# First phase of a fused attention and MLP kernel: block totals in PSUM for the key scaling, another engine for part of the query scaling, another order of loads

## The diff under test

Six things change, all for batch 0. In levels 3, 4 and 5 the keys are scaled with totals (of 4, 8 and 16 tokens) that ScalarE has copied to free PSUM banks. The even queries' first scaling moves from GpSimd to VectorE, as does the scaling of queries in levels 6 and 7 (first_queries). VectorE computes all of group 0's totals, and half of group 1's, before the first takes, and alpha is loaded before the keys. The copies of Ad's blocks into A move ahead of level 6, on both engines. The low parts of w1 are made by VectorE, spread over the last steps. Pieces 3 to 5 of w1 are loaded to a buffer of their own without waiting, and the first three pieces of w2 are loaded ahead of the next group's attention inputs.

```diff
--- before.py
+++ after.py
@@ -200,9 +200,11 @@
 
 LAST_STEPS = [(g, n) for n in range(MASKED, STEPS) for g in range(GROUPS)]
 
-SPLITS = {(1, MASKED): [0], (0, LEVELS - 1): [1], (1, LEVELS - 1): [2], (0, T_STEP): [3], (1, T_STEP): [4],
-          (0, KV_STEP): [5]}
-SPLIT_V = {(1, LEVELS - 1): 0, (0, KV_STEP): 1, (1, KV_STEP): 2}
+HIGH1 = {(1, MASKED): [0], (0, LEVELS - 1): [1], (1, T_STEP): [2, 3], (1, KV_STEP): [4, 5]}
+LOW1 = {(0, LEVELS - 1): [0], (1, LEVELS - 1): [1], (0, AV_STEP): [2], (1, AV_STEP): [3], (0, AV_STEP + 1): [4],
+        (1, AV_STEP + 1): [5]}
+SPLIT_V = {(1, LEVELS - 1): [0, 1], (1, KV_STEP): [2]}
+IN_PSUM = range(3, MASKED)
 SPLITS1 = {("xu", 0): [W1_PIECES], ("u", 0): [W1_PIECES + 1], ("u", 1): [W1_PIECES + 2]}
 SPLITS2 = {2: W1_PIECES + 3, 3: W1_PIECES + 4, 4: W1_PIECES + 5}
 VECTOR_SLOTS = [vector_slots(slots) for slots in SLOTS]
@@ -245,6 +247,7 @@
         at_x2 = o
         x2s, o = place("x2s", [P, QT, DB * TILE], o)
         staged = x2s[:, :, :].rearrange("p a b -> p (a b)")
+        early, _ = place("early", [P, STAGE * PIECE], o + 2 * 4 * DB * FF1 + 4 * STAGE * PIECE)
         at_w1 = o
         w1h, o = place("w1h", [P, DB, FF1], o, F32R)
         w1l, o = place("w1l", [P, DB, FF1], o, F32R)
@@ -351,6 +354,7 @@
         ld_bias = sem("ld_bias")
         ld_x2 = sem("ld_x2")
         ld_piece1 = [sem(f"ld_piece1{i}") for i in range(STAGE)]
+        ld_early = [sem(f"ld_early{i}") for i in range(STAGE)]
         ld_piece2 = [sem(f"ld_piece2{i}") for i in range(2)]
         zeroed_q = [sem(f"zeroed_q{g}") for g in range(GROUPS)]
         zeroed_a = [sem(f"zeroed_a{g}") for g in range(GROUPS)]
@@ -361,7 +365,7 @@
         al_used = [sem(f"al_used{g}") for g in range(GROUPS)]
         tot_ready = [sem(f"tot_ready{g}") for g in range(GROUPS)]
         q_ready = [sem(f"q_ready{g}") for g in range(GROUPS)]
-        q_even = [sem(f"q_even{g}") for g in range(GROUPS)]
+        tot_psum = [sem(f"tot_psum{g}") for g in range(GROUPS)]
         k_ready = [sem(f"k_ready{g}") for g in range(GROUPS)]
         qd_ready = [sem(f"qd_ready{g}") for g in range(GROUPS)]
         score_done = [sem(f"score_done{g}") for g in range(GROUPS)]
@@ -411,8 +415,10 @@
 
         def slot(n):
 
+            if STAGE <= n < W1_PIECES:
+                return early[:, (n - STAGE) * PIECE:(n - STAGE + 1) * PIECE], ld_early[n - STAGE], 16
             if n < NW1:
-                return staged[:, n % STAGE * PIECE:(n % STAGE + 1) * PIECE], ld_piece1[n % STAGE], 16 * (n // STAGE + 1)
+                return staged[:, n % STAGE * PIECE:(n % STAGE + 1) * PIECE], ld_piece1[n % STAGE], 16 * max(n // STAGE, 1)
             m = n - NW1
             return pieces[:, m % 2, :], ld_piece2[m % 2], 16 * (m // 2 + 1)
 
@@ -458,6 +464,11 @@
         def level_bank(w, n, first):
 
             return w.SB[1] if first else score_bank(w, n)
+
+        def psum_total(w, L):
+
+            bank, first = (w.SB[0], 0) if L == 4 else (w.SB[2], 0 if L == 8 else FLAT // 8)
+            return bank[0:ROWS, first:first + FLAT // L]
 
         def keys_ready(a, n):
 
@@ -495,9 +506,9 @@
                 load_keys(a, g, first)
 
             def load_piece(n):
-                if n < NW1 and n >= STAGE:
-
-                    sp.wait_ge(w_lo, n - STAGE + 1)
+                if W1_PIECES <= n < NW1:
+
+                    sp.wait_ge(w_lo, n - W1_PIECES + 1 if n < W1_PIECES + STAGE else n - STAGE + 1)
                 elif n >= NW1 + 2:
                     sp.wait_ge(w_lo, n - 1)
                 where, loaded, _ = slot(n)
@@ -529,10 +540,10 @@
                 sp.sem_inc(mid_stored[t], 16)
             for g in range(GROUPS):
                 load_queries(0, g, True)
-                load_keys(0, g, True)
                 load_decay(0, g, True)
                 if g == 0:
                     sp.dma_start(masks[:, :], mask_d).then_inc(ld_mask, 16)
+                load_keys(0, g, True)
             for n in range(STAGE):
                 load_piece(n)
             for g in range(GROUPS):
@@ -542,9 +553,9 @@
             sp.dma_start(V_in[:, :], v_w).then_inc(ld_uv, 16)
             for n in range(STAGE, W1_PIECES):
                 load_piece(n)
-            load_group(1, 0, False)
             for n in range(W1_PIECES, W1_PIECES + STAGE):
                 load_piece(n)
+            load_group(1, 0, False)
             for n in range(W1_PIECES + STAGE, NW1):
                 load_piece(n)
             for b in range(BATCH - 1):
@@ -634,15 +645,12 @@
             for g, w in enumerate(spaces):
                 for x in (w.A, w.St):
                     nc.gpsimd.memset(x[:, :, :, :], 0.0).then_inc(zeroed_a[g], 1)
-            for g, w in enumerate(spaces):
-                pool.wait_ge(ld_al[g], 16)
-                pool.wait_ge(qd_ready[g], 2)
-                nc.gpsimd.tensor_tensor(even(Q[g][:, :], 1), even(Q[g][:, :], 1), even(w.tot[1], 1), ALU.mult
-                                        ).then_inc(q_even[g], 1)
-            for n in range(2, LEVELS):
+            for n in range(2, MASKED):
                 for g in range(GROUPS):
                     scale_q(0, g, n)
-            for n in range(W1_PIECES + STAGE):
+
+            pool.wait_ge(w_lo, W1_PIECES)
+            for n in range(W1_PIECES, W1_PIECES + STAGE):
                 split_low(n)
             for b in range(BATCH - 1):
                 for g in range(GROUPS):
@@ -987,8 +995,18 @@
                 act.wait_ge(score_done[g], n)
                 spread(0, g, n, True)
 
+            def total_copies(g):
+                w = space(0, g)
+
+                act.wait_ge(tot_ready[g], 4)
+                act.wait_ge(zeroed_s, 4)
+                for L in (4, 8, 16):
+                    nc.scalar.copy(psum_total(w, L), w.tot[L]).then_inc(tot_psum[g], 1)
+
             def square_copies(a, g, rows):
                 w = space(a, g)
+                if a == 0:
+                    act.wait_ge(zeroed_a[g], 1)
 
                 act.wait_ge(a_dve[g], MASKED * (a + 1))
                 for r in rows:
@@ -1028,8 +1046,8 @@
                             last = nc.scalar.copy(w.A[0:HALF, p * NCH:(p + 1) * NCH, hh, HALF:CH],
                                                   bank.rearrange("p (u t) -> p u t", t=HALF))
                         last.then_inc(a_act[g], 1)
-                if n == KV_STEP:
-                    square_copies(a, g, QUARTERS[:2] if first else QUARTERS)
+                if n == KV_STEP and not first:
+                    square_copies(a, g, QUARTERS)
                 if n == Y_STEP - 1:
 
                     if first:
@@ -1127,15 +1145,18 @@
                 act.wait_ge(normed, NT * b + s + 1)
                 nc.scalar.copy(vh[:, s, :], vf[:, s, :]).then_inc(vh_done, 1)
 
-            for n in range(MASKED):
+            for g in range(GROUPS):
+                att_start(0, g, True)
+                first_spread(g, 1)
+                total_copies(g)
+            for n in range(2, MASKED):
                 for g in range(GROUPS):
-                    if n == 0:
-                        att_start(0, g, True)
-                    else:
-                        first_spread(g, n)
+                    first_spread(g, n)
             for g, n in LAST_STEPS:
+                if n == MASKED:
+                    square_copies(0, g, QUARTERS[:2])
                 att_step(0, g, n, True)
-                for m in SPLITS.get((g, n), []):
+                for m in HIGH1.get((g, n), []):
                     split_high(m)
 
             for b in range(BATCH - 1):
@@ -1194,7 +1215,12 @@
                     dve.wait_ge(a_dve[g], n + 1)
 
                 dve.wait_ge(score_done[g], SCORES * a + (SCORES if n == LEVELS - 1 else n + 1))
-                t = w.tot[L].rearrange("p (n two) -> p n two", two=2)[:, :, 1:2]
+                t = w.tot[L]
+                if a == 0 and n in IN_PSUM:
+
+                    dve.wait_ge(tot_psum[g], n - IN_PSUM[0] + 1)
+                    t = psum_total(w, L)
+                t = t.rearrange("p (n two) -> p n two", two=2)[:, :, 1:2]
                 kk = even(w.K[:, :], L)
                 nc.vector.tensor_tensor(kk, kk, t.broadcast_to([ROWS, FLAT // (2 * L), L]), ALU.mult
                                         ).then_inc(k_ready[g], 1)
@@ -1241,20 +1267,42 @@
                 qq = odd(Q[g][:, :], 1).rearrange("p n l -> p (n l)")
                 nc.vector.tensor_tensor(qq, qq, w.tot[2], ALU.mult).then_inc(q_ready[g], 1)
 
+            def first_queries(g, n):
+
+                L = block_size(n)
+                dve.wait_ge(score_done[g], SCORES if n == LEVELS - 1 else n + 1)
+                dve.wait_ge(q_ready[g], n - 1)
+                t = space(0, g).tot[L].rearrange("p (n two) -> p n two", two=2)[:, :, 0:1]
+                qq = odd(Q[g][:, :], L)
+                nc.vector.tensor_tensor(qq, qq, t.broadcast_to([ROWS, FLAT // (2 * L), L]), ALU.mult
+                                        ).then_inc(q_ready[g], 1)
+
```

(43 more changed lines are left out.)

## The program it belongs to

```python
for t in range(S):                                        # attention
    state = alpha[:, :, t, :, None] * state + einsum('bhd,bhe->bhde', k[:, :, t], v[:, :, t])
    y[:, :, t] = einsum('bhd,bhde->bhe', q[:, :, t], state)

h = x.transpose(0, 2, 1) @ U @ V                          # x (4, 768, 384); U (768, 32), V (32, 768)
u = x + h.transpose(0, 2, 1)
x = u + relu(u @ w_ch1) @ w_ch2                           # w_ch1 (384, 1536), w_ch2 (1536, 384)

h = relu(x @ w_in)                                        # w_in (384, 1024)
u, v = h[..., :512], h[..., 512:]
v_n = (v - mean(v)) / sqrt(var(v) + 1e-6)
v_s = einsum('ts,bsd->btd', w_spatial, v_n) + b_spatial[None, :, None]
out = (u * v_s) @ w_out
```

## Baseline

| | before |
|---|---|
| time, median of 3 (lowest to highest) | 782.8 us (780.49 to 791.04) |
| time of the profiled execution | 789.09 us, its span 787.3 us |
| PE / PEld busy | 723.1 us (92%) / 683.8 us (87%) |
| DVE / ACT / POOL busy | 356.8 us (45%) / 329.8 us (42%) / 225.5 us (29%) |
| chain that ended last | PE 86%, DVE 6%, issue 3%, DMA 2%, ACT 2% |
| first matmul of the MLP's w1 product (L799) | 98.61 us from the start |

### One profiled run, no edit

The page is one execution under the profiler, slowest core; times in us unless marked ns, Lnnn a source line. Parts: engine busy times, 40 slices in busy tenths (PEclk is TensorE's granted clock), DMA queues, the critical chain, the costliest instruction groups (busy, mean ns, idle before and its releaser), DMA issues.

```text
span 787.3 us, 25653 instructions
## 1 busy us (share of the span) xinstructions
PE 723.1 (92%) x11408; PEld 683.8 (87%) x11408; DVE 356.8 (45%) x595; ACT 329.8 (42%) x570; POOL 225.5 (29%) x153
## 2 busy tenths in 40 slices
PE   2366589999999979999999999999999999999998
PEld 2365588999989969899999989998998999999998
DVE  5989346554465444465555241213521531531531
ACT  5356554644654533644643432233332422413411
POOL 8446128222045022025122042241141033033021
PEclk9986879999999999999999999999999999999999
DMA  9103550140140140140100034204003003001001
GB/s 305 51 2 97 168 155 4 38 133 4 37 133 3 38 133 2 37 133 3 37 34 3 2 94 131 75 24 150 1 11 111 1 1 120 0 0 60 0 0 60
DMA packets 15693, 47.12 MB, mean 60 GB/s; under 512 B 1681, under 2 KB 8081, under 8 KB 15089
## 3 DMA queue, kind: packets, MB, share of 16 engines
q1 hardware_dynamic: 15600, 45.73, 18.3%
HBM read 36.29 MB, written 9.44 MB: 58 GB/s over the span
## 4 chain that ended last, share of the span: by engine, by line
PE 86%; DVE 6%; issue 3%; DMA 2%; ACT 2%; SPq 0%; DVEq 0%
PE HB L799 26%; PE ZB L799 9%; PE ZB L876 7%; PE ZB L878 6%; PE ZB L877 6%; PE SB L799 6%; PE SB L676 4%; PE ZB L912 3%; PE HB L912 3%; PE SB L781 2%; PE SB L912 2%; PE SB L790 2%; PE HB L917 2%; PE ZB L917 2%; PE SB L736 2%
## 5 line engine op out<-in xcount | busy, mean ns | idle before, releaser
L1346 DVE SCALAR_TENSOR_TENSOR hid_lo<-HB,hid_hi 128x384 fp32r<-128x384 f32 x96 | 53.5, 557 | 158.8 <-ACT hid_hi L1094 158.1
L1094 ACT ACTIVATE hid_hi<-HB 128x384 fp32r<-128x384 f32 x96 | 47.3, 493 | 168.2 <-PE HB L799 168.0
L799 PE MATMUL HB<-uh,w1h 128*128 128x384 f32 x288 | 104.9, 364 | 7.6 <-issue 5.3
L876 PE MATMUL ZB<-hid_hi,w2h 128*128 128x384 f32 x288 | 99.4, 345 | 1.8 <-issue 1.8
L799 PE MATMUL HB<-ul,w1h 128*128 128x384 f32 x288 | 98.3, 341 | 0.0
L799 PE MATMUL HB<-uh,w1l 128*128 128x384 f32 x288 | 98.1, 341 | 0.0
L878 PE MATMUL ZB<-hid_lo,w2h 128*128 128x384 f32 x288 | 97.4, 338 | 0.0
L877 PE MATMUL ZB<-hid_hi,w2l 128*128 128x384 f32 x288 | 97.0, 337 | 0.0
L626 POOL TENSOR_TENSOR gl<-gated,gh 128x384 fp32r<-128x384 f32 x32 | 32.4, 1014 | 179.4 <-ACT gh L1109 179.4
L959 ACT COPY Qd<-Q 48x768 f32<-48x768 f32 x84 | 73.0, 870 | 9.7 <-POOL Q L595 3.8
L595 POOL TENSOR_TENSOR Q<-Q,bk 112x768 f32<-112x768 f32 x14 | 26.0, 1857 | 165.5 <-ACT Qd L959 164.8
(11 more groups left out here) (217 smaller groups left out, 1483.2 us busy)
## 6 DMA issues: line engine op xcount, KB each, us to landing
Q<-in_q SPq DMA_DIRECT2D x8, 672.0 KB, 7.5
K<-in_k SPq DMA_DIRECT2D x7, 672.0 KB, 4.7
AL<-in_al SPq DMA_DIRECT2D x7, 672.0 KB, 6.4
x2s<-in_w SPq DMA_DIRECT2D x12, 384.0 KB, 7.5
Vt<-in_v SPq DMA_DIRECT2D x8, 576.0 KB, 8.7
mid<-x2s SPq DMA_DIRECT2D x8, 576.0 KB, 3.7
x<-mid SPq DMA_DIRECT2D x4, 1152.0 KB, 6.2
out<-o_sb SPq DMA_DIRECT2D x24, 192.0 KB, 1.8
```

Of the source, the lines that this page charges most:

```text
L799: last = nc.tensor.matmul(dst, weights(x, w), moving(y, m), start=(n == 0 and x == y == 0), stop=(n == total - 1 and y == 1))
L876: nc.tensor.matmul(bank, w2h[:, i, cols], hi, start=(i == 0), stop=False)
L1094: nc.scalar.activation(hid_hi[:, i % HID, :], HB[i % 2][:, 0:TILE], ACT.Relu).then_inc(h_hi, 1)
L1346: nc.vector.scalar_tensor_tensor(hid_lo[:, i % HID, :], HB[i % 2][:, 0:TILE], 0.0, hid_hi[:, i % HID, :].bitcast(F32), ALU.max, ALU.subtra ...
```

## Forecast, written ahead of the run

VectorE, stretched beside GpSimd, was taken to work without pause in the first phase, and TensorE nearly throughout the MLP. Terms of 21 us, less 3, gave 765 us, with 755 to 777 holding it 8 times in 10.

## Timing with the edit

New time over old: 0.9668, so faster.

The changed kernel takes 761.24 us (median of 4, 757.27 to 770.92) against 785.41 us (median of 4, 780.49 to 791.04) for the kernel before. The ratio is 0.9668, with a 95% interval of 0.9577 to 0.976; one of the four, 770.92 us, counted as slow and is not in the ratio, which takes in a fifth execution of 758.43 us in its place. Its profiled execution took 764.89 us, with a span of 763.1 us; the mean granted clock in it was 0.993, before 0.974.

A forecast was written before the change was run, and what follows sets the result against it.

The forecast's parts named there:

- What the first phase gains passes to the end one for one: MLP from 98.6 us: TensorE is busy nearly throughout, so time gained before it shortens the whole kernel equally.
- Totals early, level 2 starts 7 us sooner: First totals: computed early without GpSimd's even queries, 2.90 and 2.52 us come near 0.95 and 0.56; level 2 about 7 sooner.
- Totals in PSUM, 3 us: Levels 3 to 5: totals read from PSUM should not collide with GpSimd, gaining about 3 us.
- The last steps up to the states, 4 us: Level 6 to the states: copies and key scalings shorten, VectorE takes on query scalings and w1 low parts; net gain 4 us.
- Copies of Ad done before they are needed, 2 us: Products within the chunk: the copies are done long before them, gaining 2 us.
- Pieces of w2 in time, 5 us: Splits of u: ScalarE's 5.67 us of waiting for w2, which held back TensorE, goes; gain 5 us.
- 3 us taken off, for ScalarE's spreads as the floor of a level and for the last low parts: Deduction of 3 us: spreads, 1.8 us a group and level, become a level's floor; w1's last low parts burden VectorE late.
- The way to the other side, a longer queue on VectorE and a low clock, 786 us: VectorE's added work and later keys lengthen its queue, TensorE's clock stays low further into the MLP; gain eaten, 786 us.

## Looking back

### Why the prediction was right

The forecast was 765 us with a range of 755 to 777; the kernel takes 761.24. The main cause of the gain is that VectorE is no longer stopped beside GpSimd in the first phase. With 18 us of multiplications put on the idle GpSimd, which held nothing else up, VectorE's own went from 0.95 to between 2.4 and 2.6 us, the first w1 matmul came 14.6 us later and the kernel took 780.8 us instead of 761.2. With GpSimd's share of the last steps and the late copies put back, the first w1 matmul came 5.9 us later. The second cause is the order of the loads: with it alone put back the first w1 matmul came 5.0 us later.

The terms summed to 21 us, and the stretches that they name gained 21.4. That they agree so closely is luck in part: the early totals gave 3.7 us less than forecast, and the last steps 2.7 and the levels between them 1.1 more.

**What the first phase gains passes to the end one for one.** Right. The first w1 matmul comes 21.4 us earlier (98.61 to 77.24), the end of the span 24.2. The other 2.8 us come before the last w1 group and are in no term of my sum. In the first 40 us of the w1 product the granted clock averaged 0.89 of full speed before and 0.91 after, while the changed kernel with its last steps put back had 1.00 there and needed 5.2 us less from its first to its last w1 group than the changed kernel in its profiled execution. So I don't count the 2.8 us as the change's. But the clock may hold a further gain that no run isolates: three of the five executions of the changed kernel had a mean granted clock of 1.00 over the whole span and took 757.3 to 758.4 us, while none of the fifteen executions of the kernel before whose clock is on record was above 0.993.

**Totals early, level 2 starts 7 us sooner.** Half right: the mechanism held, and the first totals took 0.96 and 0.55 us instead of 2.90 and 2.52, but level 2 started 3.3 us sooner (31.88 to 28.60). The mis-sized step is the rest of group 1's totals. I had them short; they are three instructions of 48 elements or fewer, and took 4.54 us beside GpSimd's first query scalings. Moved ahead of the first take, they and the one before them took 0.92 us together, and level 2 came 3.3 us sooner counted from the first take (2.4 in the trace's own time, as its inputs landed 0.9 us later): together with the 3.3 us gained already, that is near the 7 of the forecast. Yet the w1 product gained only 2.0 (1.1 in the trace's own time) and the total nothing that could be measured (ratio 0.9676 against 0.9668), because level 2's key scalings then ran beside GpSimd instead (2.13 us where 1.50).

**Totals in PSUM, 3 us.** The stretch from level 2 to the last take of level 5 gained 4.1 us, but PSUM's own share is 1.6: with the totals read from SBUF again the six key scalings took 7.80 us instead of 5.70 and the w1 product came 1.6 us later (1.9 from the first take of level 2). I had charged the whole of the stretch seen before (up to 2.32 us for an instruction of 0.96) to the operand. The remaining 2.5 us were not isolated by a run. The seven key scalings of the stretch took 11.19 us before and 7.21 after, which is nearly all of the 4.1; in the trace ScalarE's spreads of levels 2 and 3 end by 28.8 us, as level 2's take begins, and GpSimd's scalings of these levels by 30.5, so that they fell beside few of VectorE's key scalings; that this is the 2.5 us is read from the trace and not shown. The Trainium skill, page SBUF — State Buffer, section Who interferes with whom, says that a VectorE instruction with two SBUF inputs contends with a GpSimd instruction that reads SBUF and not with one that only writes it, while one with a single SBUF input outside the two-port modes doesn't contend. The traces agree: 0.95 us with one input in PSUM beside GpSimd's query scalings, 1.37 to 1.53 with both in SBUF, and 0.95 with both in SBUF beside memsets.

**The last steps up to the states, 4 us.** The forecast was that the copies and three key scalings lose 9 us of stretch and VectorE takes on 5.7 us of other engines' work. Right in kind and too small: 6.7 us. I took the 2.62 us of the second pair of copies for their time alone; it is 1.12, so the copies gave back 6.5 and 1.5 us, not 5 in all. With GpSimd's query scalings and low parts alone put back, the states came 5.1 us and the w1 product 5.1 us later, with a key scaling of 5.77 us in the place of 0.96, even though VectorE then had ten instructions fewer. With the copies put back as well it was 5.9. So it was right that four query scalings and six low parts more on VectorE cost less than GpSimd beside it. After the change the chain from 43.85 to 56.2 us is ScalarE's (copies of scores into A, then of the transposed keys), no longer VectorE's. TensorE is shorter here too, in no term of my sum: the two products for the states took 1.84 and 1.72 us before and 1.10 each after, at a granted clock of 0.54 (nearly all at the lower level, 1.2 GHz) and 1.00 (2.4 GHz). The granted clock alone doesn't explain it, since with the last steps put back they took 1.84 and 1.81 us at 1.00; what does is open.

**Copies of Ad done before they are needed, 2 us.** From the states to the token mix the traces gained 1.9 us. Before, TensorE's products within the chunk had waited 1.09 us for ScalarE's copy of Ad, and they don't now; another 0.6 us is the second product for the states, 1.72 us before and 1.10 after. With the copies alone put back late, the token mix came 2.7 us later, but 1.9 of it were lost before the states, on VectorE's queue, and only 0.8 in this stretch. So the mechanism is right, and the number partly luck.

**Pieces of w2 in time, 5 us.** Right: 5.4 us in the traces, 5.0 with the order of loads alone put back, when ScalarE waited 6.01 us for the first piece. The queue issued in order: before, the queries waited 15.4 us for the products with the states and were issued at 82.57 us, and w2's pieces behind them at 83.89; in the changed kernel the pieces were issued between 51.8 and 63.7 us.

**3 us taken off, for ScalarE's spreads as the floor of a level and for the last low parts.** This failed: the sum without it is 762 us, and 761.24 was measured. The floor was near (two spreads are 3.4 us, and takes of group 0 in levels 3 to 5 follow each other by 3.6 and 3.5 us), but levels before had taken up to 5.8, so it took nothing from the sum. The last low parts were done at 65.96 us, before alpha landed at 69.3, in time that VectorE would have waited.

**The way to the other side, a longer queue on VectorE and a low clock, 786 us.** It did not happen. VectorE's busy time fell from 356.8 to 349.4 us although it has 12 instructions more (607 against 595).

What is not settled: by the runs and traces, 3.3 us for the early totals, 1.6 for PSUM, 5.9 for the last steps as a whole and 5.0 for the loads make 15.8 of the 21.4 us up to the w1 product. Such losses don't simply add up: GpSimd's share of the last steps put back alone cost 5.1 us, the late copies alone 5.8 and both together 5.9, so the 15.8 is a tally and not a division of the gain. The first of these was read from the traces and not run by itself, and the other 5.6 us belong to what no run undid by itself. The load of w1's pieces 3 to 5 into a buffer of their own, the larger lead of the queries, and collisions that are longer when all of them are there are candidates, and none was tested.

### What to carry to other kernels

Where VectorE's like instructions have different durations (0.96 and 2.32 us for the same shape), look at what GpSimd does at that moment before counting elements: moving work from GpSimd to VectorE can shorten VectorE's own queue, and a small instruction beside GpSimd can lose as much as a large one (here some 1.3 us each). Take the shortest duration of a form in the whole trace, and not its neighbour's, as its time alone. In a DMA queue that issues in order, as this one did, put ahead what is needed next and can be issued now: here a transfer that waited for a buffer held up those behind it (5.0 us at the w1 product), and so did one that waited for a low part of a weight (3.1 us).

### What the runs showed of the hardware that was not expected

- Three multiplications of 48 elements and fewer on 112 partitions took 4.54 us beside GpSimd's multiplications; ahead of them, those three and one of 96 elements took 0.92 us. That is some 1.3 us lost by each (an estimate: 4.54 less 0.66, over three), as much as a key scaling of 768 elements lost (0.96 to 2.25), so the loss did not shrink with the size of what was stopped.
- Memsets on GpSimd left VectorE's two-input multiplications at 0.95 us, but stretched its copies from SBUF to SBUF from 1.12 to 2.98 and 3.19 us a pair. The Trainium skill, page SBUF — State Buffer, section Who interferes with whom, has both: copies and casts can enter a two-port mode and then contend with any GpSimd instruction. The trace agrees: a pair is longer by 1.9 and 2.1 us.
- The stop works both ways: GpSimd's query scalings took 1.53 us beside key scalings that read PSUM, and 2.24 us beside those that read SBUF.
- A delay of 2.7 or 2.4 us at the token mix grew to 5.8 and 6.2 us at the w1 product (with the copies of Ad put back late, and with memsets added on GpSimd). The span between the two was 7.8 us in the changed kernel and 10.9, 11.4 and 11.7 us in the three runs in which the next group's alpha landed 1.1 to 1.9 us after the start of the token mix and not just before it.
